# Score masks as products of four 64x64 tiles, query turns moved, and the last quotient in halves

### What does this kernel compute?

```python
k_sum = k.reshape(B, H, nb, block, D).max(axis=3)      # block = 32
v_sum = v.reshape(B, H, nb, block, D).mean(axis=3)
mask_l = np.abs(pos[:, None] - pos[None, :]) < window  # window = 16
scores_s = scale * einsum('bhsd,bhnd->bhsn', q, k_sum) + np.log(block)
scores_l = np.where(mask_l, scale * q @ k.T, -1e9)
a = softmax(concatenate([scores_l, scores_s], -1))
x = a @ concatenate([v, v_sum], 2)                      # 2 x 8 x 768 x 64 -> 1536 x 512
g = x @ w_gate
x = (g * sigmoid(g) * (x @ w_val)) @ w_out              # hidden 1536
h = x @ w2_in                                           # hidden 2048
P = a0 + a1*h + a2*h**2 + a3*h**3
Q = 1 + |b0|*|h| + |b1|*h**2
out = (P / (Q + 1e-6)) @ w2_out
```

### What does the change do?

Masks: `pick` and `masks` hold 64 rows twice. Instead of two products of 128x128 weights per group, four 64x64 tiles write masks and the first part of the logarithm, and four small products of `ones` with `logs` (48 columns) add its two other parts. Turns: query tile 3 is turned at steps 6 and 8 instead of 8 and 9, tile 4 at 9 and 10 instead of 10 and 13. The end: the last numerator comes behind the fraction before it, ScalarE makes the high part of the last quotient but one, and the last quotient is worked out in two halves of 256 tokens, of which the first releases two of the four token tiles of the last `out2`.

```diff
-        pick = sb("pick", [P, P], BF16)
+        pick = sb("pick", [P, TQ], BF16)
+        ones = sb("ones", [P, TQ], BF16)
+        logs = sb("logs", [P, NS], BF16)
@@
-        Q_STEPS = {2: (1, 2), 3: (8, 9), 4: (10, 13), 5: (15, 16)}
+        Q_STEPS = {2: (1, 2), 3: (6, 8), 4: (9, 10), 5: (15, 16)}
@@ gpsimd: constants
+            log_parts = bf16_parts(float(np.log(BLOCK)))
+            nc.gpsimd.memset(pick[:], 0.0).then_inc(const_step, 1)
+            nc.gpsimd.memset(ones[:], 1.0).then_inc(const_step, 1)
...
+            nc.gpsimd.memset(logs[:], log_parts[1] / (TQ // 2)).then_inc(const_step, 1)
...
+            nc.gpsimd.memset(masks[0:TQ, :, TK:KEYS], log_parts[0]).then_inc(const_step, 1)
+            steps += 2
+            for side in range(2):
+                low = side * TQ + TQ // 2
+                pool.wait_ge(const_step, steps)
+                nc.gpsimd.memset(logs[low:low + TQ // 2], log_parts[2] / (TQ // 2)).then_inc(const_step, 1)
+                steps += 1
+            pool.wait_ge(const_step, steps)
+            nc.gpsimd.tensor_copy(masks[TQ:P], masks[0:TQ]).then_inc(const_step, 1)
@@ scalar
+            def high_part(m):
+                act.wait_ge(g_ready, m + 1)
+                act.wait_ge(w_o_free, N1 + m + 1)
+                nc.scalar.mul(hid[:, m % 2, HI], r_bank(m), -1.0).then_inc(hid2_hi, 1)
@@
                 cut_high2_out(m - 2)
                 if m == N2:
+                    high_part(m - 2)
                     first_reciprocal(m - 1)
@@ vector: quotient(m) is cut in fraction (three operations), high_part and low_part (one each)
-            for m in range(2, N2):
+            for m in range(2, N2 - 1):
                 numerator(m)
                 quotient(m - 1)
-            quotient(N2 - 1)
+            fraction(N2 - 2, N2 - 2)
+            numerator(N2 - 1)
+            low_part(N2 - 2, N2 - 2)
+            for i in range(2):
+                half = slice(i * (TOKENS // 2), (i + 1) * (TOKENS // 2))
+                fraction(N2 - 1, N2 - 1 + i, half)
+                high_part(N2 - 1, N2 - 1 + i, half)
+                low_part(N2 - 1, N2 - 1 + i, half)
@@ tensor: scores(g)
-                for a in range(2):
-                    mm(banks[:, a, :, 0:KEYS], pick[:],
-                       masks[:, kind, :].unsqueeze(1).to_broadcast([P, HP // 2, KEYS]), start=True, stop=False)
+                tiles = [(slice(a * D, (a + 1) * D), slice(c * TQ, (c + 1) * TQ), a)
+                         for a, c in ((0, 0), (1, 1), (0, 1), (1, 0))]
+                for side, to, a in tiles:
+                    mm(banks[to, a, :, 0:KEYS], pick[side],
+                       masks[side, kind, :].unsqueeze(1).to_broadcast([D, HP // 2, KEYS]), start=True, stop=False)
+                for side, to, a in tiles:
+                    mm(banks[to, a, :, TK:KEYS], ones[side],
+                       logs[side].unsqueeze(1).to_broadcast([D, HP // 2, NS]), start=False, stop=False)
@@ tensor: out2(m)
                 for t in range(NT):
+                    if m == N2 - 1 and t == NT // 2:
+                        pe.wait_ge(hid2_ready, m + 2)
```

More of the change, by code:

```diff
@@ L405, in _ @@
                                     pattern=[[-1, P]], channel_multiplier=1).then_inc(ident_ready, 1)
-            nc.gpsimd.memset(pick[:], 1.0).then_inc(const_step, 1)
+            log_parts = bf16_parts(float(np.log(BLOCK)))
+            nc.gpsimd.memset(pick[:], 0.0).then_inc(const_step, 1)
+            nc.gpsimd.memset(ones[:], 1.0).then_inc(const_step, 1)
             nc.gpsimd.memset(masks[:], 0.0).then_inc(const_step, 1)
             nc.gpsimd.memset(avg[:], 1.0 / BLOCK).then_inc(const_step, 1)
-            steps = 4
+            nc.gpsimd.memset(logs[:], log_parts[1] / (TQ // 2)).then_inc(const_step, 1)
+            steps = 6
             pool.wait_ge(const_step, steps)
-            for a in range(2):
-                m = pick[0:TQ, a * TQ:(a + 1) * TQ]
-                nc.gpsimd.affine_select(out=m, in_=m, compare_op=ALU.is_equal, fill=0.0, base=0,
+            for base in (0, -TQ):
+                nc.gpsimd.affine_select(out=pick[:], in_=pick[:], compare_op=ALU.not_equal, fill=1.0, base=base,
                                         pattern=[[-1, TQ]], channel_multiplier=1).then_inc(const_step, 1)
                 steps += 1
+                pool.wait_ge(const_step, steps)
             for i, off in enumerate((0, WINDOW, 2 * WINDOW)):
@@ L432, in _ @@
                                     pattern=[[-P, NTILE], [BLOCK // 2, NS]], channel_multiplier=-1).then_inc(const_step, 1)
-            steps += 1
[L434 to L440, removed]
+            nc.gpsimd.memset(masks[0:TQ, :, TK:KEYS], log_parts[0]).then_inc(const_step, 1)
[5 more added lines that the diff above has]
+                steps += 1
+            pool.wait_ge(const_step, steps)
+            nc.gpsimd.tensor_copy(masks[TQ:P], masks[0:TQ]).then_inc(const_step, 1)
+            steps += 1
             pool.wait_ge(const_step, steps)
@@ L875, in numerator, with fraction @@
                                                op1=ALU.mult).then_inc(p3_ready, 1)
-            def quotient(m):
+            def fraction(m, n, at=slice(0, TOKENS)):
                 u = m % 2
-                d, p, r = tmp[:, 1, u], tmp[:, 2, u], r_bank(m)
+                d, p, r = tmp[:, 1, u, at], tmp[:, 2, u, at], r_bank(m)[:, at]
                 dve.wait_ge(r_ready, m + 1)
@@ L882, in quotient @@
                                                op1=ALU.mult).then_inc(e_ready, 1)
-                dve.wait_ge(e_ready, m + 1)
+                dve.wait_ge(e_ready, n + 1)
                 nc.vector.scalar_tensor_tensor(out=r, in0=d, scalar=-2.0, in1=r, op0=ALU.add,
                                                op1=ALU.mult).then_inc(f_ready, 1)
-                dve.wait_ge(f_ready, m + 1)
+                dve.wait_ge(f_ready, n + 1)
                 dve.wait_ge(p3_ready, m + 1)
@@ L889, in quotient, with high_part, low_part @@
                                                op1=ALU.mult).then_inc(g_ready, 1)
-                dve.wait_ge(g_ready, m + 1)
+            def high_part(m, n, at=slice(0, TOKENS)):
+                dve.wait_ge(g_ready, n + 1)
                 dve.wait_ge(w_o_free, N1 + m + 1)
[L892 to L895, removed]
+                nc.vector.tensor_scalar(hid[:, m % 2, HI, at], r_bank(m)[:, at], -1.0, None,
+                                        ALU.mult).then_inc(hid2_hi, 1)
+            def low_part(m, n, at=slice(0, TOKENS)):
+                dve.wait_ge(hid2_hi, n + 1)
+                nc.vector.scalar_tensor_tensor(out=hid[:, m % 2, LO, at], in0=r_bank(m)[:, at], scalar=-1.0,
+                                               in1=hid[:, m % 2, HI, at].bitcast(F32), op0=ALU.mult,
                                                op1=ALU.subtract).then_inc(hid2_ready, 1)
+            def quotient(m):
+                fraction(m, m)
+                high_part(m, m)
+                low_part(m, m)
             numerator(0)
```

### What does the profiler show before the change?

The page is one execution under the profiler, slowest core; times in us unless marked ns, Lnnn a source line. Parts: engine busy times, 40 slices in busy tenths (PEclk is TensorE's granted clock), DMA queues, the critical chain, the costliest instruction groups (busy, mean ns, idle before and its releaser), DMA issues.

```text
span 643.8 us, 9969 instructions
## 1 busy us (share of the span) xinstructions
PE 629.6 (98%) x3574; PEld 511.4 (79%) x3575; DVE 386.7 (60%) x596; ACT 353.1 (55%) x715; POOL 360.0 (56%) x296
## 2 busy tenths in 40 slices
PE   8998899999999999999999999999999999999996
PEld 4776678888888888888888887888888888888885
DVE  4787742222242222242222269999889889988885
ACT  4886832222232222232222368887787777887774
POOL 3555644444444444444444456777777777677763
PEclk9999999999999999999999999999999999999999
DMA  9999995000000000000000050000010000100001
GB/s 243 194 229 254 257 369 226 0 1 0 0 1 0 0 0 0 0 0 0 0 0 0 21 208 0 2 2 0 1 66 2 0 1 2 66 1 0 1 1 66
DMA packets 56180, 35.59 MB, mean 55 GB/s; under 512 B 38225, under 2 KB 47441, under 8 KB 55633
## 3 DMA queue, kind: packets, MB, share of 16 engines
q1 hardware_dynamic: 56144, 35.13, 19.1%
HBM read 31.98 MB, written 3.15 MB: 55 GB/s over the span
## 4 chain that ended last, share of the span: by engine, by line
PE 88%; DVE 5%; DMA 3%; ACT 1%; issue 1%; POOL 1%; DVEq 0%; ACTq 0%; POOLq 0%
PE psum L1042 16%; PE psum L1044 16%; PE psum L1043 16%; PE psum L1118 6%; PE psum L1120 6%; PE psum L1119 6%; PE psum L1015 5%; PE psum L1017 5%; PE psum L1016 5%; DMA arena<-in_q 3%; PE psum L1003 2%; PE psum L957 1%; PE psum L978 1%; PE psum L987 1%; POOL w_in L465 1%
## 5 line engine op out<-in xcount | busy, mean ns | idle before, releaser
L1042 PE MATMUL psum<-xh,w_in 128*128 128x512 f32 (+1 forms) x480 | 187.4, 390 | 0.8 <-POOL w_in L465 0.8
L1044 PE MATMUL psum<-xh,w_in 128*128 128x512 f32 (+1 forms) x480 | 186.8, 389 | 0.0
L1043 PE MATMUL psum<-xl,w_in 128*128 128x512 f32 (+1 forms) x480 | 186.8, 389 | 0.0
L465 POOL TENSOR_TENSOR w_o<-raw,w_o 128x512 fp32r<-128x512 f32 x84 | 108.7, 1294 | 117.4 <-ACT w_o L610 84.8
L820 DVE TENSOR_TENSOR arena<-psum,arena 128x512 f32<-128x512 f32 x36 | 24.9, 691 | 189.8 <-PE psum L1044 189.8
L465 POOL TENSOR_TENSOR w_in<-raw,w_in 128x1024 fp32r<-128x1024 f32 x36 | 86.3, 2397 | 72.0 <-ACT w_in L571 72.0
L1042 PEld LDWEIGHTS psum<-xh,w_in 128*128 128x128 f32 x480 | 90.1, 188 | 20.4 <-POOL w_in L465 1.2
L1044 PEld LDWEIGHTS psum<-xh,w_in 128*128 128x128 f32 x480 | 90.1, 188 | 19.0
L1043 PEld LDWEIGHTS psum<-xl,w_in 128*128 128x128 f32 x480 | 90.1, 188 | 18.5
L610 ACT CAST w_o<-raw 128x512 fp32r (+1 forms) x36 | 22.4, 624 | 125.8 <-PE psum L1017 125.8
L528 POOL TENSOR_TENSOR arena<-arena 128x512 f32<-128x512 f32 x48 | 62.3, 1298 | 44.0 <-ACT arena L683 44.0
(11 more groups left out here) (81 smaller groups left out, 998.9 us busy)
## 6 DMA issues: line engine op xcount, KB each, us to landing
arena<-in_v SPq DMA_DIRECT2D x24, 192.0 KB, 5.2
arena<-in_moe_w_in SPq DMA_DIRECT2D x1, 4096.0 KB, 16.7
raw<-in_moe_w_gate SPq DMA_DIRECT2D x3, 1024.0 KB, 8.3
raw<-in_moe_w_val SPq DMA_DIRECT2D x3, 1024.0 KB, 7.6
raw<-in_moe_w_out SPq DMA_DIRECT2D x1, 3072.0 KB, 11.1
out<-raw SPq DMA_DIRECT2D x12, 256.0 KB, 2.2
arena<-in_q SPq DMA_DIRECT2D x4, 512.0 KB, 5.9
raw<-in_moe_w_out SPq DMA_DIRECT2D x4, 512.0 KB, 5.9
```

The lines of the kernel that those rows point to most:

```text
L465: nc.gpsimd.tensor_tensor(dst[LO], src, dst[HI].bitcast(F32), ALU.subtract).then_inc(lo_done, 1)
L1042: mm(bank, wh, xh[:, m, tok], start=(m == 0), stop=False)
L1043: mm(bank, wh, xl[:, m, tok], start=False, stop=False)
L1044: last = mm(bank, wl, xh[:, m, tok], start=False, stop=(m == KT - 1))
```

### What were the times without the change?

| | before |
|---|---|
| median of 3 runs (lowest to highest) | 645.59 us (644.86 to 646.23) |
| the profiled execution's own time | 645.53 us |
| its span | 643.8 us |
| TensorE busy | 629.6 us (98%) |
| VectorE busy | 386.7 us (60%) |
| ScalarE busy | 353.1 us (55%) |
| GpSimd busy | 360.0 us (56%) |
| TensorE's granted clock | 9 tenths or more in all 40 slices |
| the chain that ended last | PE 88%, DVE 5%, DMA 3% |

### Faster or slower?

About level: a run takes 0.3% less time than it did.

The changed kernel takes 643.9 us (median of 16 runs, 642.2 to 646.08) where the kernel before took 645.97 us beside it (16 runs, 644.86 to 648.42): ratio 0.997, interval 0.996 to 0.998, so about 2 us faster. The profiled execution took 642.94 us with a span of 641.2 us, 2.6 us less than before.

What follows compares the result with a forecast made beforehand. TensorE was taken as busy between attention and the second layer's end, waiting on VectorE at the end and on query loads in attention; -1.4, -0.3 and -1.2 sum to -2.9 us: 642.7 us, range 640.6 to 644.9.

Steps and rivals of the forecast that it cites:

- the 1.5 us forecast for attention: Attention stage: -0.3 us counted for the mask products and -1.2 us for the moved query halves.
- The end: Second layer's end: TensorE's stops on VectorE shrink, the last quotient starts about 0.9 us earlier, third token tile 1.4 us earlier: -1.4 us.
- The masks: Attention's mask products: between -0.07 and +0.09 us for each of 24 groups, perhaps two thirds showing; counted as -0.3 us.
- The moved turns: Attention's query loads: moved query halves free their place for the last query tile sooner, cutting TensorE's wait; counted as -1.2 us.
- The strongest way to the other side: Attention: small products issue-bound, 0.12 us more per group, query loads only shift their wait; loses 2.5 us: 646.7 us; slower 0.05.

### Why was the prediction right in direction and in the end, and wrong on attention?

The forecast was 642.7 us, in the range 640.6 to 644.9; measured were 643.9 us, 2.1 us below the kernel before (ratio 0.997), where 2.9 us had been forecast. That the sum came so near is in part luck: the end gave 0.4 us more than forecast, and the 1.5 us forecast for attention are not found.

The main cause of the gain is the rearranged end of the second layer. From the first product of the layers to the last product TensorE took 562.02 us before, 560.21 us with the whole change and 560.23 us with the end part alone (the last numerator behind the fraction before it, one rounding on ScalarE, the last quotient in halves), which as a kernel took 644.39 us beside 645.75 us, ratio 0.9977 (0.9964 to 0.999).

Point by point:

- **The end: -1.4 us forecast, -1.8 us measured.** The forecast said that TensorE's two stops there (1.14 and 0.58 us, both for VectorE) go when VectorE does first what TensorE needs next, and when the last quotient comes in halves. The mechanism was right. The term was mis-sized at the order of VectorE's work: the last quotient was taken to start 0.9 us earlier and started 1.3 us earlier (631.84 us, with the layers' start 0.72 us earlier, against 633.88 us). Before, VectorE had idled 0.40 us ahead of the last numerator for its input; with a fraction in front of it that input is there. And the rounding that took VectorE 0.69 us runs on ScalarE beside the numerator. That these 0.40 us are the missing ones is read from the traces, not tried. With the last quotient left whole the stage took 560.72 us: the order and the rounding on ScalarE together give 1.30 us, the halves 0.49 us more. By the forecast's own mark, the start of the third token tile, the gain is 2.0 us (636.45 against 639.14 us, with the 0.72 us taken off); the last product keeps 1.8 of it.
- **The masks: -0.3 us forecast, nothing that shows.** The forecast priced the eight small products in place of two large ones at -0.07 to +0.09 us for each of 24 groups, two thirds of it to show; that is -1.1 to +1.4 us, with the middle at +0.2, so its -0.3 is a choice that these terms don't give. Per group TensorE saved 0.08 us (2.48 against 2.56 us from group to group), just beyond the low edge. With the masks alone the kernel took 647.31 us beside 645.75 us, ratio 1.0008 (0.9992 to 1.0024). The step that failed is that two thirds of the saving show: TensorE stood ready 0.9 us earlier at two turns of query tiles and waited there for the loads, and in the trace a stop of 1.90 us before a product with the values, with half the clock behind it, took more than all that had been saved.
- **The moved turns: -1.2 us forecast, no gain found.** This step failed in its mechanism. It said that halves of two query tiles, turned one to three groups sooner, free their place sooner, and that this ends the wait for the query tile loaded into it. With the moved turns alone the kernel took 645.71 us beside 645.75 us, ratio 1.0005 (0.9989 to 1.002). In the changed kernel the last query tile was asked for 3.4 us earlier, took 8.42 us instead of 5.52 and landed 0.5 us earlier; TensorE waited 1.75 us for it instead of 0.84 (none, and 1.06 us, in two more traces of the old attention code). The forecast in effect took the duration of a load as fixed, though the queues stood full: from 15 to 65 us their share was 0.99 before and 1.05 after, at 228 and 226 GB/s.
- **The strongest way to the other side**, 646.7 us with small products at 0.12 us more per group and a wait for queries that only shifts, was partly right: the query loads only shifted their wait. The eight small products cost less than the two large ones, not more.

What holds up attention was tried from two sides, both on the changed kernel. With 4 MB of weights taken out of the queues until group 21, groups 10 to 19 took 22.70 us instead of 24.67, without a wait for queries, in one trace; traces of other variants with the weights in place took as little as 23.46 us. With only the first two weight loads issued later, behind groups 15 and 16 instead of 13 and 15, the load of the last query tile took 4.8 us instead of 8.42 and came in time, but a product with the values stood 2.29 us, and the kernel took 645.99 us (12 runs). So what else is in the queues decides when the query tile lands, and taking it out of one load's way moved the wait to another load. That full queues are the limit of the whole second half is likely, by these traces, and not shown. In the first half, where there are no weights, the full share and the waits at tiles point the same way, but no run here took tiles or values out, so it is argued only.

The Trainium skill, page "DMA: Bandwidth & Descriptors", section Specifications, asks for transfers of at least 512 B for line rate; the trace of the kernel before agrees in direction: 38,225 of its 56,180 packets are under 512 B, and in the stretch of mostly query, key and value tiles the full queues move 228 GB/s (15 to 65 us, with the first weights from 50 us on) where with mostly weights they move 339 GB/s (75 to 97 us, share 1.02). No run here changed the packets' size.

Left open: whether masks and turns together help a little. The whole change at 643.9 us stands against the end part alone at 644.39 us, not measured side by side, and unchanged attention code took 63.40, 63.78 and 64.41 us in three traces. The clock has a part in this. In 5 of the 16 runs of the changed kernel TensorE's mean granted clock was 0.997 instead of 0.999 to 1.00, and these took 645.4 us in the median where the other eleven took 643.2. Runs at 0.997 or less were 3 of 35 for the kernel before (647.3 to 649.4 us, the others 645.7 us in the median), none of 12 with the end part alone, 2 of 12 with the turns alone, 4 of 12 with the masks alone and 11 of 12 with the first weights later. So the change may gain more than 2 us in most executions and give it back in some, where attention stops long enough for the clock to fall; that it makes these more frequent is suggested by the counts and not shown.

### What carries over to other kernels?

Before a load is counted as earlier because its place comes free earlier, look at the share of the queues in that stretch: here it was about 1, and a request that came 3.4 us sooner landed 0.5 us sooner. What a faster engine saves in such a stretch can go into waits, as the masks' 0.08 us per group did. And a difference of 1 us between two traces of such a stage says nothing before the scatter of unchanged code is known: it was 1.0 us for the old attention code and 3.3 us up to group 10 for the new. At a kernel's end, where nothing hides a chain any more, lay out the operations of each engine one by one: putting the work that the next product needs ahead of the rest and one rounding on an engine that had room gave 1.30 us together, and cutting the last tile in halves so that its second part runs beside the products of the first 0.49 us.

### What did the runs show of the hardware?

A stop of TensorE of some 2 us in attention can cost more than itself. With the first weights later, behind a stop of 2.29 us that began at 68 us, the granted clock was 0.50, that is 1.2 GHz, from 72 to 74 us, and sixteen score products took 1.00 us instead of 0.61. With the weights out of the queues, behind a stop of 1.75 us that began at 37 us, it was 0.50 from 40 to 42 us; with the masks alone, behind one of 1.90 us, it was 0.50 from 70 to 72 us. But behind a stop of 1.75 us in the changed kernel (it ended at 61.13 us) it stayed at 1.00, so the length of the stop alone does not tell. That the clock has these two levels, half rate after idling and full rate when busy, is what the Trainium skill says in "TensorE: Matmul & The Clock Gate", section What's actually happening; the trace agrees, with 0.50 and 1.00 as the levels of the rows above.

Four products of 64x64 weights and 240 columns and four of 48 columns, in bf16, took 0.16 us from the first start to the start of what followed (33.14 to 33.30 us of the changed kernel), where two of 128x128 weights and 240 columns took 0.30 us (33.85 to 34.15 us of the kernel before). Of this difference of 0.14 us, 0.09 us is a later start behind the transposes (0.58 instead of 0.49 us); the scores behind them took 0.54 instead of 0.57 us. Together that is the 0.08 us per group.

From the first product of the layers to the last product of the kernel, seven traces agree within 0.04 us where the end is the same (562.02, 562.02 and 561.99 us; 560.21, 560.23 and 560.25 us; 560.72 us with the last quotient whole), while attention, with loads in its way, scatters by 1 us and more.
